# A float32 attention and mixture-of-experts kernel: zero products spread over the first four score blocks, and another order of snapshot, sums, low parts and casts around the first Strassen pair

## The edit

Zero products (`fill`) now stand ahead of each of the first four blocks' scores and in other numbers. On TensorE the last outer product of iteration KW - 1 is given in two tiles, one behind "A12 B21", one behind "S3 T3". On ScalarE the casts of weight pairs 2 and 3 and of expert 1's first pair move behind the snapshot, C22 and C22, and the T4 cast of chunk 0 moves behind block 19's exponentials. On VectorE the transforms are cut into smaller functions: T4 of chunk 0 is made after block 19's maximum, T3 and T2 of chunk 1 ahead of the last low part of iteration KW - 1, and that iteration's two sums are taken before U2 and after C22 of the first pair, rather than both in the second pair.

```diff
--- before.py
+++ after.py
@@ -37,7 +37,7 @@
-FILLERS = (6, 2, 3, 2, 1)
+FILLERS = (6, 1, 1, 1, 3, 2, 1)
@@ -851,18 +851,15 @@
                 last.then_inc(x2_turned, 1)
 
             pe.wait_ge(zeros_set, 1)
-            fill(turned_bank(0), FILLERS[0])
-            scores(0)
-            scores(1)
-            fill(turned_bank(0), FILLERS[1])
-            scores(2)
-            scores(3)
-            fill(turned_bank(0), FILLERS[2])
+            for w in range(PAIRS):
+                fill(turned_bank(0), FILLERS[w])
+                scores(w)
+            fill(turned_bank(0), FILLERS[4])
             pe.wait_ge(ident_made, 1)
             turn(0)
-            fill(turned_bank(1), FILLERS[3])
+            fill(turned_bank(1), FILLERS[5])
             turn(1)
-            fill(value_bank(0), FILLERS[4])
+            fill(value_bank(0), FILLERS[6])
             values(0)
             turn(2)
             scores(4)
@@ -908,8 +905,11 @@
             winograd_product(KW, 0, "A11 B11")
             outer_of_pair(KW, 0, 0)
             winograd_product(KW, 0, "A12 B21")
-            outer_of_pair(KW, 0, 1)
-            for name in FIRST_PRODUCTS[2:]:
+            outer_product(KW - 1, FC - 1, range(0, 1))
+            for name in FIRST_PRODUCTS[2:5]:
+                winograd_product(KW, 0, name)
+            outer_product(KW - 1, FC - 1, range(1, 2))
+            for name in FIRST_PRODUCTS[5:]:
                 winograd_product(KW, 0, name)
             for k in range(KW, START[MOE]):
                 for p in range(FP):
@@ -1124,15 +1124,14 @@
             high_pair(0, 1)
             high(1, 5)
             steps_of_block(17)
-            high_t(0, 0, "T4")
             exponentials(19)
             high(1, 6)
             take_turned(18)
+            high_t(0, 0, "T4")
             attention_hi(18)
             take_turned(19)
             attention_hi(19)
             high(1, 7)
-            high_pair(0, 2)
             for t in ("T1", "T3", "T2"):
                 high_t(0, 1, t)
             for k in range(KW, START[MOE]):
@@ -1141,16 +1140,19 @@
                     x2 = X2_TURNS[p] if k == START[MOE] - 1 else ()
                     snapshot(k, p)
                     if k == KW and p == 0:
+                        high_pair(0, 2)
                         high_t(0, 1, "T4")
                     high_quarter(k, p, "C11")
                     high_t_of_step(t_step(k, p, 0))
-                    if k == KW and p == 0:
-                        high_pair(0, FP - 1)
                     if is_first(k) and p == 0:
                         high_pair(e, FP - 1)
-                    if is_last(k) and p:
+                    if is_last(k) and p and (k, p) != (KW, 1):
                         high_pair(e + 1, p - 1)
                     high_quarter(k, p, "C22")
+                    if (k, p) == (KW, 0):
+                        high_pair(0, FP - 1)
+                    if (k, p) == (KW, 1):
+                        high_pair(1, 0)
                     if x2:
                         high_x2(x2[0])
                     high_t_of_step(t_step(k, p, 1))
@@ -1304,18 +1306,20 @@
                                                in1=h_hi[:, s % RING, 0:n].bitcast(F32),
                                                op0=ALU.max, op1=ALU.subtract).then_inc(lo_moe, 1)
 
+            def take_sum(k, t):
+                e, i = expert_of(k), ITER[k][1] // P + t
+                dve.wait_ge(tile_summed, TILES_BEFORE[k] + t + 1)
+                if e == 0:
+                    nc.vector.tensor_scalar_mul(acc[:, i, :], sum_bank(k, t), prob[:, i, 0:1]).then_inc(kept, 1)
+                elif e < MOE:
+                    nc.vector.scalar_tensor_tensor(out=acc[:, i, :], in0=sum_bank(k, t), scalar=prob[:, i, e:e + 1],
+                                                   in1=acc[:, i, :], op0=ALU.mult, op1=ALU.add).then_inc(kept, 1)
+                else:
+                    nc.vector.tensor_tensor(acc[:, i, :], ps_o[:, t, :], acc[:, i, :], ALU.add).then_inc(kept, 1)
+
             def take_sums(k):
-                e = expert_of(k)
                 for t in range(tiles_of(k)):
-                    i = ITER[k][1] // P + t
-                    dve.wait_ge(tile_summed, TILES_BEFORE[k] + t + 1)
-                    if e == 0:
-                        nc.vector.tensor_scalar_mul(acc[:, i, :], sum_bank(k, t), prob[:, i, 0:1]).then_inc(kept, 1)
-                    elif e < MOE:
-                        nc.vector.scalar_tensor_tensor(out=acc[:, i, :], in0=sum_bank(k, t), scalar=prob[:, i, e:e + 1],
-                                                       in1=acc[:, i, :], op0=ALU.mult, op1=ALU.add).then_inc(kept, 1)
-                    else:
-                        nc.vector.tensor_tensor(acc[:, i, :], ps_o[:, t, :], acc[:, i, :], ALU.add).then_inc(kept, 1)
+                    take_sum(k, t)
 
             def low_x2(i):
                 dve.wait_ge(x2_hi, i + 1)
@@ -1331,52 +1335,62 @@
                     .then_inc(halves_added, 1)
                 steps[0] += 1
 
-            def low_t(g, d, t, source):
+            def made(g, d, t):
+                return T_MADE.index((g, d, t)) + 1
+
+            def make_t1(g, d):
+                first, second = halves(START[1] + g)
+                st0, st1, _ = t_temporaries(g, d)
+                dve.wait_ge(xa_lo, BLOCKS if g or d else BLOCKS - PAIRS - 2)
+
+                if g and d == 0:
+                    dve.wait_ge(pair_lo, 2 * FP)
+                elif g:
+                    dve.wait_ge(t_lo_done, made(g, d, "T1") - 1)
+                add_parts(st0, d, second)
+                add_parts(st1, d, first)
+                dve.wait_ge(halves_added, steps[0])
+                nc.vector.tensor_tensor(st1, st0, st1, ALU.subtract).then_inc(t_made, 1)
+
+            def make_t3_t2(g, d):
+                st0, st1, st2 = t_temporaries(g, d)
+                add_parts(st2, HALF + d, halves(START[1] + g)[1])
+                dve.wait_ge(halves_added, steps[0])
+                nc.vector.tensor_tensor(st0, st2, st0, ALU.subtract).then_inc(t_made, 1)
+                dve.wait_ge(t_made, made(g, d, "T3"))
+                nc.vector.tensor_tensor(st2, st2, st1, ALU.subtract).then_inc(t_made, 1)
+
+            def make_t4(g, d):
+
+                _, st1, st2 = t_temporaries(g, d)
+                dve.wait_ge(t_lo_done, made(g, d, "T1"))
+                dve.wait_ge(t_made, made(g, d, "T2"))
+                add_parts(st1, HALF + d, halves(START[1] + g)[0])
+                dve.wait_ge(halves_added, steps[0])
+                nc.vector.tensor_tensor(st1, st1, st2, ALU.subtract).then_inc(t_made, 1)
+
+            def low_t(g, d, t):
                 hi, lo = t_parts(g, d, t)
...
+                source = t_temporaries(g, d)[{"T1": 1, "T3": 0, "T2": 2, "T4": 1}[t]]
+                dve.wait_ge(t_hi_done, made(g, d, t))
                 nc.vector.tensor_tensor(lo, source, hi.bitcast(F32), ALU.subtract).then_inc(t_lo_done, 1)
 
-            def transform(g, d, step):
+            def low_ts(g, d, names):
+                for t in names:
+                    low_t(g, d, t)
 
             def transform_step(chunk_and_step):
                 if chunk_and_step:
-                    transform(1, *chunk_and_step)
+                    d, step = chunk_and_step
+                    if step == 0:
+                        make_t1(1, d)
+                    elif step == 1:
+                        make_t3_t2(1, d)
+                    elif step == 2:
+                        low_t(1, d, "T1")
+                        make_t4(1, d)
+                    else:
+                        low_ts(1, d, ("T3", "T2", "T4"))
 
             def combine(k, p, name):
 
@@ -1476,42 +1490,48 @@
             maximum(16)
             attention_lo(14)
             low(1, 3)
-            transform(0, 0, 0)
+            make_t1(0, 0)
             invert(16)
             mask(17)
             attention_lo(15)
             maximum(17)
             low(1, 4)
-            transform(0, 0, 1)
+            make_t3_t2(0, 0)
             invert(17)
             mask(18)
             attention_lo(16)
             maximum(18)
             low(1, 5)
-            transform(0, 0, 2)
+            low_t(0, 0, "T1")
             invert(18)
             mask(19)
             maximum(19)
+            make_t4(0, 0)
             attention_lo(17)
             invert(19)
             low(1, 6)
             attention_lo(18)
-            transform(0, 0, 3)
+            low_ts(0, 0, ("T3", "T2", "T4"))
             attention_lo(19)
-            transform(0, 1, 0)
+            make_t1(0, 1)
+            make_t3_t2(0, 1)
             low(1, 7)
-            for step in (1, 2, 3):
-                transform(0, 1, step)
+            low_ts(0, 1, ("T1", "T3", "T2"))
+            make_t4(0, 1)
+            low_t(0, 1, "T4")
+            take_sum(KW - 1, 0)
             for k in range(KW, START[MOE]):
                 for p in range(FP):
```

(13 more changed lines are left out.)

## The computation

```python
def _attn_ref(q, k, v):                      # q, k, v: 2 x 8 x 576 x 64
    scores = scale * np.matmul(q, k.transpose(0, 1, 3, 2))
    ...                                      # band of 32 keys; heads 4 to 7 with dilation 4
    attn = np.exp(scores)                    # behind the row maximum
    attn = attn / (np.sum(attn, axis=-1, keepdims=True) + 1e-09)
    return np.matmul(attn, v)

def _moe_ref(x, domain_probs, w1, w2):       # x: 1152 x 512; 4 experts, 1024 hidden
    for e in range(E):
        h = np.maximum(x @ w1[e], 0.0)
        out += p[:, e:e + 1] * (h @ w2[e])

def _moe2_ref(x, w_in, w_out, a, b):         # 2048 hidden
    h = x @ w_in
    P = a[0] + a[1] * h + a[2] * h2 + a[3] * h3
    Q = 1.0 + np.abs(b[0]) * np.abs(h) + np.abs(b[1]) * h2
    return (P / (Q + 1e-06)) @ w_out
```

## The kernel as it stood

| | us |
|---|---|
| time before, median of 3 runs (lowest, highest) | 642.93 (640.93, 643.23) |
| the profiled execution's own time | 643.32 |
| its span | 641.5 |
| TensorE busy | 632.1 (99%) |
| VectorE busy | 400.9 (62%) |
| ScalarE busy | 324.2 (51%) |
| GpSimd busy | 292.0 (46%) |

### Profiler output for the unedited kernel

The page is one execution under the profiler, slowest core; times in us unless marked ns, Lnnn a source line. Parts: engine busy times, 40 slices in busy tenths (PEclk is TensorE's granted clock), DMA queues, the critical chain, the costliest instruction groups (busy, mean ns, idle before and its releaser), DMA issues.

```text
span 641.5 us, 10706 instructions
## 1 busy us (share of the span) xinstructions
PE 632.1 (99%) x3984; PEld 560.8 (87%) x3984; DVE 400.9 (62%) x774; ACT 324.2 (51%) x752; POOL 292.0 (46%) x307
## 2 busy tenths in 40 slices
PE   9999989999999999999999999999999999999998
PEld 7887868898989898989898898889989999889996
DVE  5555886337654546325445325438988888889896
ACT  6887743333321433212333212346887777877774
POOL 5785766574110785300794101245722576732221
PEclk9999999999999999999999999999999999999999
DMA  8974212121100122100132100201520000001011
GB/s 245 294 185 150 85 34 99 39 94 67 34 1 1 56 103 72 35 1 0 66 99 66 33 2 1 67 33 50 203 109 2 1 1 2 1 0 50 2 49 49
DMA packets 22771, 39.76 MB, mean 62 GB/s; under 512 B 3584, under 2 KB 4224, under 8 KB 22720
## 3 DMA queue, kind: packets, MB, share of 16 engines
q1 hardware_dynamic: 22720, 39.09, 18.8%
HBM read 36.72 MB, written 2.36 MB: 61 GB/s over the span
## 4 chain that ended last, share of the span: by engine, by line
PE 92%; DVE 3%; ACT 2%; DMA 1%; issue 1%; SPq 0%; POOL 0%; DVEq 0%; ACTq 0%
PE banks L813 45%; PE banks L785 24%; PE banks L726 18%; PE banks L698 1%; PE banks L679 1%; ACT scratch L949 1%; DMA scratch<-in_qk_plain 1%; PE banks L669 1%; PE banks L849 1%; PE banks L686 0%; DVE t_lo L1338 0%; ACT x_hi L963 0%; DVE acc L1318 0%; DVE t_stage L1358 0%; ACT scratch L959 0%
## 5 line engine op out<-in xcount | busy, mean ns | idle before, releaser
L813 PE MATMUL banks<-w_hi,h 128*128 128x512 f32 x512 | 169.8, 395 | 0.0
L1399 DVE TENSOR_TENSOR stage<-banks,stage 128x320 f32<-128x320 f32 (+1 forms) x140 | 64.1, 461 | 97.4 <-PE banks L785 93.1
L813 PEld LDWEIGHTS banks<-w_hi,h 128*128 128x128 f32 x512 | 96.2, 188 | 20.6
L1675 POOL TENSOR_TENSOR w_lo<-raw,w_hi 128x512 fp32r<-128x512 f32 x32 | 41.5, 1317 | 132.6 <-ACT w_hi L1005 132.6
L813 PE MATMUL banks<-w_lo,h 128*128 128x512 f32 x256 | 101.2, 395 | 0.0
L1689 POOL TENSOR_TENSOR h_lo<-rational,h_hi 128x384 fp32r<-128x384 f32 x47 | 47.6, 1014 | 108.7 <-ACT h_hi L1202 108.7
L1050 ACT ACTIVATE h<-stage 128x320 fp32r<-128x320 f32 (+1 forms) x84 | 37.1, 447 | 97.5 <-DVE stage L1399 97.2
L726 PE MATMUL banks<-x_hi,w_hi 128*128 128x384 f32 (+1 forms) x256 | 84.9, 332 | 0.0
L726 PE MATMUL banks<-x_lo,w_hi 128*128 128x384 f32 (+1 forms) x256 | 82.7, 323 | 0.0
L726 PE MATMUL banks<-x_hi,w_lo 128*128 128x384 f32 (+1 forms) x256 | 82.5, 322 | 0.0
L1406 DVE SCALAR_TENSOR_TENSOR h<-stage,h 128x320 fp32r<-128x320 f32 (+1 forms) x84 | 55.5, 670 | 24.1 <-ACT h L1050 22.2
(11 more groups left out here) (143 smaller groups left out, 1502.8 us busy)
## 6 DMA issues: line engine op xcount, KB each, us to landing
raw<-in_weights SPq DMA_DIRECT2D x48, 256.0 KB, 3.0
raw<-in_weights SPq DMA_DIRECT2D x20, 512.0 KB, 3.6
raw_last<-in_weights SPq DMA_DIRECT2D x16, 256.0 KB, 5.7
scratch<-in_v SPq DMA_DIRECT2D x16, 192.0 KB, 6.1
scratch<-in_qk_dil SPq DMA_DIRECT2D x8, 320.0 KB, 5.5
out_t<-acc SPq DMA_DIRECT2D x9, 256.0 KB, 2.1
scratch<-in_qk_plain SPq DMA_DIRECT2D x8, 272.0 KB, 5.4
scratch<-in_qk_rest SPq DMA_DIRECT2D x2, 256.0 KB, 5.1
```

Source lines behind the costliest of these rows:

```text
L813: last = nc.tensor.matmul(sum_bank(k, t), h[:, cols], w[:, f, :], start=f == 0 and i == 0, stop=f == FC - 1 and i == 2)
L1399: nc.vector.tensor_tensor(out, bank, to, ALU.add).then_inc(combined, 1)
L1675: last = nc.gpsimd.tensor_tensor(w1_lo[:, 2 * p + c].rearrange("p a b -> p (a b)"), raw1[:, c], w1_hi[:, 2 * p + c].rearrange("p a b -> p ...
```

## Timing with the edit

The kernel needs nearly the same time, 0.35% less.

The changed kernel takes 640.11 us (median of 20 runs, 639.12 to 642.74) against 642.98 us (20 runs) before, 2.9 us less. The ratio of the times is 0.9965 (95% interval 0.9951 to 0.9979), which is 2.3 us (1.4 to 3.2), as are the means, 640.66 and 642.91 us: the times of either kernel lie in groups, which moves a median more than a mean. The profiled execution of after has a span of 637.2 us against 641.5, 4.3 us less; 2.2 us of that difference lie in the start, and the experiments show that they are not the change's.

What follows compares the result with a forecast made beforehand. TensorE is busy 632.1 of 641.5 us, so only its waits can be won, with VectorE the limit up to U2. About 1.2 us from the first pair and 0.8 us of waits make 2.0 us: 640.8 us, range 638.7 to 642.6.

Steps and rivals of the forecast that it cites:

- the attention tail: End of attention, before the first Strassen pair: it may end half a microsecond earlier.
- TensorE's waits are what can be won: TensorE, busy 632.1 of 641.5 us: only waits can be won, 2.2 us for the snapshot and 1.0 us for VectorE's combinations.
- VectorE stays the limit up to U2: First pair: VectorE still sets when U2 comes, and U2 had only 0.40 us of slack.
- GpSimd leaves the T1 stretch: VectorE's T1 difference in chunk 1, 2.02 us against about 0.49 uncontended: about 1.5 us off the chain.
- The same 2.10 us fall among the low parts and T4 and give back 1 us: VectorE ahead of U2: GpSimd's 2.10 us now fall among its low parts and T4, giving back an estimated 1 us.
- 0.41 us from the last low part behind T3 and T2: VectorE, chunk 1: the last low part moves behind T3 and T2, 0.41 us more off the chain.
- 0.7 us lost by the sum ahead of U2: VectorE, first pair: half of the 1.40 us of sum taking moves ahead of U2, 0.7 us.
- 0.8 us won by the outer tile and the early sums: Outer tile behind S3 T3 and early sums: remove some 0.8 us of the 1.0 us of waits for combinations.
- The sum: First pair ending about 1.2 us earlier, and some 0.8 us of waits for combinations removed: 2.0 us in all.
- The zero products were counted as nothing: Start: one more zero product, the fourth block's load still sets the chain; nothing counted, up to 1 us if clock rose earlier.

## Review

### Why the prediction was right

The forecast was 640.8 us (a gain of 2.0 us, most likely within 0.5%), and the measured median is 640.11 us against 642.98, 2.9 us less; by the ratio of the times, 0.9965, the gain is 2.3 us or 0.35%. The main cause is where ScalarE casts the second half's weight pair, and so when GpSimd forms its low parts. Before, these 2.10 us of GpSimd lay on VectorE's way to T1, whose difference took 2.02 us; after, it takes 0.49 us, and the 2.2 us wait of TensorE for the snapshot is gone. In a trace of the kernel with these casts alone put back ahead of the snapshot, the T1 difference took 2.02 us again and the first two Strassen pairs 2.8 us more; 1.2 us of that is a clock of 1.2 GHz behind a wait, so the casts' place is worth 1.6 us of the 2.1 us that the traces show in all. That kernel's median was 641.73 us against 641.83 us for before on the same chip, but five of its 12 executions had a lowered mean clock and only one of before's 35; among the others it was 0.8 us under before, about what the attention tail is worth (0.76 us).

Point by point:

- TensorE's waits are what can be won, and VectorE stays the limit up to U2. Right. TensorE's waits in the stretch were 2.2 us for the snapshot and 1.0 us for VectorE before, and are 0.3 and 1.8 us after. With the pair's casts moved still later, behind C11's, VectorE reached U2 earlier and the 1.8 us fell away too.
- GpSimd leaves the T1 stretch: about 1.5 us off. Right for the difference, 2.02 to 0.49 us, but too small for the stretch: the two additions ahead of it went from 1.45 to 0.89 us, and with GpSimd's sums of the next weight pair, which also came later, the T2 difference and T1's low part went from 1.00 and 1.01 to 0.49 and 0.48 us. That is 3.1 us together. The Trainium skill, "GPSIMD Engine Reference", section "1. Specifications", says that GpSimd's SBUF interfaces are shared with VectorE and that operations with two SBUF inputs contend. The traces agree: differences with two SBUF inputs took 2.02 and 2.03 us beside GpSimd's low parts and 0.49 us without them, while one with a PSUM input took 0.48 us beside them.
- The same 2.10 us fall among the low parts and T4 and give back 1 us. Right: the T4 difference took 2.03 instead of 0.92 us and T4's addition 1.03 instead of 0.91 us, 1.2 us together. The new order also leaves VectorE 0.54 us idle for ScalarE's cast of T4, which the prediction did not count. What it did not see either is that this part was to be had as well: with the pair's casts behind C11's and the collision gone, the first pair was 2.1 us shorter again (9.1 instead of 11.2 us).
- 0.41 us from the last low part behind T3 and T2. Wrong: it is on VectorE's way to U2 in either place. With it put back the two pairs took 24.83 instead of 24.91 us, and the time was the same (639.79 against 639.76 us).
- Half a microsecond from the attention tail, where T4 of chunk 0 moves behind the last block's mask and exponentials. Right, 0.76 us; with that put back the time from block 17's turn to the first Strassen product was 12.61 us, as before (12.60), against 11.84.
- 0.7 us lost by the sum ahead of U2 and 0.8 us won by the outer tile and the early sums. Nearly right as a sum: with both sums back in the second pair the first was 0.67 us shorter and the second 1.27 us longer, a gain of 0.6 us by the early sums. The split of the tile is worth nothing: given together, one wait of 1.82 us becomes two of 1.11 and 0.58 us, and the two pairs are equal within 0.02 us.
- The sum. The terms up to the end of the first pair (1.5, 0.41 and 0.5 us off; 1 and 0.7 us back) make 0.7 us, not the 1.2 us that the prediction took from them. The traces show 1.95 us there (0.76 for the tail, 1.19 for the pair), and only 0.17 us in the second pair. That the forecast total of 2.0 us is so near the 2.1 us of the traces is in part luck: the 1.6 us on VectorE that it had left out made up for terms that were too large (the 0.41 us, and 0.8 us for the waits behind) and for the 0.54 us of idle time.
- The zero products were counted as nothing, with up to 1 us if the clock rose earlier. The count was right as far as the times can show: alone they gave 643.26 against 643.30 us (interval from 0.5 us less to 1.6 us more), and the change without them 639.97 us. The two traces, taken alone, misled here: that of after was 2.2 us ahead at block 17, for the matmuls got faster at about 5 us instead of 13.5. But with the old zero products the same lead was seen in another execution, and with the new ones the same lag. The Trainium skill, "TensorE: Matmul & The Clock Gate", section "What's actually happening", says that the number of slow matmuls at the start varies between runs of one kernel, and these traces agree.

The parts of the traces sum to 2.1 us (0.76 for the tail, 1.19 for the first pair, 0.17 for the second), within the interval of the measured gain (1.4 to 3.2 us). The medians' 2.9 us is more because the executions fall into groups. Both traces have the full clock behind the start, but many executions don't: on a third chip 12 of 23 of before and 4 of 8 of after had a mean granted clock of 0.997 or less. Among the rest the medians there are 641.62 us (11) and 639.32 us (4), 2.3 us apart, though over all they are 3.1 us apart. Five of before lie at 0.996 or less, with 643.05 to 646.23 us, and none of the 28 of after on either chip. The groups are small, and what puts an execution into one stays open.

### What to carry to other kernels

When an engine that is off the critical path shares an interface with one that is on it, move its work under operations that don't use that interface, and follow the chain that it feeds as well: casting one pair later alone cost all of the gain (643.47 us), and casting the next ones later too gave the best kernel (637.72 us). The order of an engine's work is fixed by the program, so the moved operation's own wait holds all that follows: there ScalarE stood 3.85 us for GpSimd at the next pair's cast, and TensorE then 4.18 us. The wait has to be looked up before the operation is moved. A gain of a few microseconds at the start of a single trace is not the change's until a kernel with that part alone has been timed. And where executions fall into groups by their granted clock, medians are compared within a group as well.

### What was not expected of the hardware

- The first matmuls take 0.92 us for 16 score products and then 0.56 us, but the point of the rise lay anywhere from about 4 to 13.5 us for nearly the same instructions, once with the longer durations up to 13.5 us though TensorE had not been idle since 1.05 us. The granted clock is given as 1.00 in both cases (0 to 15 us), so there the durations, not the clock column, tell it.
- A VectorE operation with two SBUF inputs that begins beside a running one of GpSimd ended 0.34 to 0.36 us after GpSimd's, in each of eight cases between the additions for T1 and U2 (six in before, two in after). The T1 difference of before began at 87.40 us, GpSimd's low parts ended at 89.07 and it ended at 89.42; the T2 difference ended at 91.71, GpSimd's sum beside it at 91.36; the T4 difference of after at 90.41, GpSimd's low parts at 90.06. What the collision costs is thus set by how much of GpSimd's operation is still to run, up to 1.5 us here.
- Waits of 1.75 and 1.97 us (the latter 5.7 us behind one of 1.43 us) were followed, some 1.4 us after the work had started again, by a granted clock of 0.50 (1.2 GHz) for some 3 us, which cost 1.2 us. Behind a wait of 4.18 us the clock was 0.50 for some 7 us, 6 of them with work, and cost 3.0 us. In the traces of after the wait of 1.82 us in the same place was not followed by it, nor was that of 2.2 us in before. Other executions differ: a trace with one such stretch has a mean clock of 0.997 or 0.996 (the mean doesn't say where it lay), and many executions have that. The seven kernels besides before whose longest wait behind the start is 1.75 us or more had 0.997 or less in 61 of 94 executions (after in 18 of 28). Three kernels whose longest is 1.2 us or less had it in none of 28, but a fourth, with waits of 1.11 and 0.58 us, in 5 of 12, and the one traced with such a stretch in its start in 1 of 6. Before, with its 2.2 us, had it in 26 of 46 on two chips and in one of 35 on another; why the chips differ stays open. A wait that is taken out of this stretch may thus be worth more than its length.
